# Linear attention with MLPs: triangular score matrix in 64x64 tiles, and the next chunk's scores beside a chunk's last stage

### Which function is being tuned?

```python
B, H, S, D = 4, 8, 768, 48          # x is then (3072, 384), d_ff 2048
for t in range(S):
    cur = np.einsum('bhd,bhe->bhde', u[None] * kt, vt)
    y[:, :, t] = np.einsum('bhd,bhde->bhe', rt, state + cur)
    state = wt[:, :, :, None] * state + np.einsum('bhd,bhe->bhde', kt, vt)
x = y.transpose(0, 2, 1, 3).reshape(B * S, H * D)
h = x @ w_in                        # first MLP
g = np.where(h >= 1, h, np.where(h <= -1, 0, (h + 1) ** 2 / 4))
x = g @ w_out
h = x @ w_in2                       # second MLP
return (h / (1 + np.exp(-1.702 * h))) @ w_out2
```

### Which lines change?

The 128x128 score matrix of a head is taken as four quarters of 64x64. The quarter in which all is masked is no longer computed nor used: the keys' earlier half meets all 128 queries (two quarters, on and beside the diagonal, written to two places), the later half only the later 64. Heads of pairs 2 and 3 have their two token halves swapped in the inputs and in the decayed keys, and the product of the keys and the decays is made in two instructions for that. The values' part is split likewise, by halves of tokens, in `begin` and `finish`. The mask and the own terms are put differently: VectorE writes the own terms times the identity (`place_own`), and a predicated copy puts the visible scores of the diagonal quarters over it (`same_scores`); ScalarE copies the full quarters (`cross_scores`). From chunk 4 on (`beside`) the scores of chunk c + 1 are computed in one group with the finish of chunk c, with the update of the state behind them, and the transposes of a chunk's keys come at 0.75 of its steps, behind its scores instead of ahead of them. The queries, the own sums and a load move to match. Besides, the programs of the engines stand in one block: each engine reads the flag at the end of its own program, in place of a common read after the block.

```diff
+HC = C // 2
+LATE_FIRST = (2, 3)
+CROSSED = (1, 2)
+IN_TURN = (0, 1, 3, 2)
+BESIDE_FROM = 4
+def beside(c):
+    return c >= BESIDE_FROM
+def transpose_step(c):
+    return between(c, 0.75 if beside(c) else 0.19)
+def cross_step(c):
+    return FINISH[c - 1] + 2 if beside(c) else between(c, 0.38) + 1
+def place_step(c):
+    return FINISH[c - 1] + 2 if beside(c) else between(c, 0.5)
+def same_step(c):
+    return FINISH[c - 1] + 2 if beside(c) else between(c, 0.65)
+def queries_step(c):
+    return between(c - 1, 0.75) if beside(c) else FINISH[c - 1]
+def half(j, n):
+    return HEADS[1 - n if j in LATE_FIRST else n]
+def own_half(j, hh):
+    return 1 - hh if j in LATE_FIRST else hh
 def out_rows(j, hh):
-    return HEADS[hh if j < 2 else 1 - hh]
+    return HEADS[1 - hh if j in CROSSED else hh]
...
                 def scores(c):
...
+                    if beside(c):
+                        wait_result(pe, c - 2)
+                        wait(pe, k_nat_ready, kept(c))
...
-                        for j in range(NJ):
-                            cols = slice(j * C, (j + 1) * C)
+                    for n in range(2):
+                        for j in IN_TURN:
                             for hh, rows in enumerate(HEADS):
-                                last = nc.tensor.matmul(a_banks[hh][:, cols], k_dec[b][rows, cols],
-                                                        r_dec[b][rows, cols], start=True, stop=True)
+                                to, at = half(j, n), j * C + n * HC
+                                keys = k_dec[b][rows, j * C + to.start:j * C + to.stop]
+                                if n == 0:
+                                    out_ps = blocks(att_ps, to, same_at(hh, j), (cross_at(hh, j) - same_at(hh, j), 2), (1, HC))
+                                    asked = blocks(r_dec[b], rows, j * C, (HC, 2), (1, HC))
+                                else:
+                                    out_ps = att_ps[to, same_at(hh, j):same_at(hh, j) + HC]
+                                    asked = r_dec[b][rows, at:at + HC]
+                                last = nc.tensor.matmul(out_ps, keys, asked, start=True, stop=True, skip_group_check=True)
...
+                def add_values(c, j, hh, n, start, to=None):
+                    h, rows, tokens = 2 * j + hh, out_rows(j, hh), half(j, n)
+                    if n == 0:
+                        weighed = blocks(a_sb, tokens, a_same_at(hh, j), (a_cross_at(hh, j) - a_same_at(hh, j), 2), (1, HC))
+                    else:
+                        weighed = a_sb[tokens, a_same_at(hh, j):a_same_at(hh, j) + HC]
...
+                    y = y.rearrange("p (n c) -> p n c", n=2) if n == 0 else y[:, HC:C]
+                    return nc.tensor.matmul(y, v, weighed, start=start, stop=True, skip_group_check=True)
...
                                     elif stage == "finish":
-                                        finish(c)
+                                    if c + 1 < CHUNKS and beside(c + 1):
+                                        scores(c + 1)
                                         if keeps(c):
-                                            update(c)
+                                            update(c, True)
+                                        wait(pe, aa_done, c + 2)
+                                        begin(c)
+                                    else:
+                                        begin(c)
+                                        if keeps(c):
+                                            update(c, False)
+                                    finish(c)
...
-                    def scores(c):
-                        wait(dve, aa_done, c + 1)
-                        wait(dve, masks_made, 2)
-                        for hh in range(2):
-                            nc.vector.tensor_tensor(pairs(a_banks[hh][:, :]), pairs(a_banks[hh][:, :]),
-                                                    before[:, :, :].to_broadcast([P, NJ, C]), ALU.mult).then_inc(a_masked, 1)
...
+                def place_own(c):
...
+                    ids = blocks(ident_half, WHOLE, 0, (0, 2), (0, NJ), (1, HC))
+                    sums = blocks(own, WHOLE, 0, (NJ, 2), (1, NJ), (0, HC))
+                    nc.vector.tensor_tensor(blocks(a_sb, WHOLE, 0, (NT, 2), (HC, NJ), (1, HC)), ids, sums,
+                                            ALU.mult).then_inc(own_placed, 1)
+                def same_scores(c):
...
+                    seen_by = blocks(before_half, WHOLE, 0, (0, 2), (0, NJ), (1, HC)).bitcast(I32)
+                    nc.vector.copy_predicated(blocks(a_sb, WHOLE, 0, (NT, 2), (HC, NJ), (1, HC)), seen_by,
+                                              blocks(att_ps, WHOLE, 0, (same_at(1, 0), 2), (HC, NJ), (1, HC))).then_inc(a_ready, 1)
+                def cross_scores(c):
...
+                    nc.scalar.activation(blocks(a_sb, WHOLE, a_cross_at(0, 0), (NT, 2), (1, 2 * HC)),
+                                         blocks(att_ps, WHOLE, cross_at(0, 0), (cross_at(1, 0) - cross_at(0, 0), 2), (1, 2 * HC)),
+                                         ACT.Copy).then_inc(cross_done, 1)
...
-        bad = nc.values_load(w_flag[0:1, 0:1], min_val=-P, max_val=0)
-        with nc.If(bad != 0):
-            general_attention()
-            program(chunked=False)
+            @block.tensor
+            def _(pe):
+                main.pe(pe)
+                pe.wait_ge(flag_set, 1)
+                bad = pe.value_load(w_flag[0:1, 0:1], min_val=-P, max_val=0)
+                with pe.If(bad != 0):
...
```

More of the change, by code:

```diff
@@ L52, with sync, scalar, vector @@
 RAW_TILES = 1
+BESIDE_FROM = 4
+class EnginePrograms:
+    def sync(self, f):
+        self.sp = f
+    def scalar(self, f):
+        self.act = f
+    def vector(self, f):
+        self.dve = f
+    def tensor(self, f):
+        self.pe = f
+    def gpsimd(self, f):
+        self.pool = f
 def main_tiles():
@@ L95, in kept, with blocks @@
     return c - c // CPB
+def half(j, n):
+    return HEADS[1 - n if j in LATE_FIRST else n]
+def own_half(j, hh):
+    return 1 - hh if j in LATE_FIRST else hh
 def out_rows(j, hh):
-    return HEADS[hh if j < 2 else 1 - hh]
-def value_order(c):
-    return (KC, 0, 1, 2) if c == 0 else range(NJ)
+    return HEADS[1 - hh if j in CROSSED else hh]
+def blocks(t, rows, at, *dims):
+    row = t[:, :].ap[0][0]
+    return bass.AP(t[:, :].tensor, rows.start * row + at, [[row, rows.stop - rows.start], *map(list, dims)])
 def restarts(c):
@@ L165, in build @@
         state_sum = sb("state_sum", [P, NJ, HP])
-        ident = sb("ident", [P, P])
-        before = sb("before", [P, 1, C])
+        ident = sb("ident", [P, P + HC])
+        before = k_nat[:, 0:C]
+        ident_half = sb("ident_half", [P, HC])
+        before_half = sb("before_half", [P, HC])
         restart = sb("restart", [P, NJ, CW], BF16)
@@ L182, in build, with same_at, cross_at, a_same_at @@
         x_ps = [att_ps[:, n * 512:(n + 1) * 512] for n in range(3)]
-        a_banks, y_bank, u_bank = (x_ps[2], x_ps[0]), att_ps[:, 768:1280], att_ps[:, 1280:1536]
+        WHOLE = slice(0, P)
+        def same_at(hh, j):
+            return (0, 1152)[hh] + j * HC
+        def cross_at(hh, j):
+            return (384, 1408)[hh] + j % 2 * HC
+        def a_same_at(hh, j):
+            return hh * NT + j * HC
+        def a_cross_at(hh, j):
+            return hh * NT + 256 + j % 2 * HC
+        def y_part(j, rows):
+            return att_ps[rows, 256 * (j + 1):256 * (j + 1) + C]
+        def u_part(j, rows):
+            return att_ps[rows, (640, 704, 896, 960)[j]:(640, 704, 896, 960)[j] + HP]
+        def y_parts(n):
+            return blocks(att_ps, WHOLE, 256, (256, n), (1, C))
         def nc_sem(name):
@@ new lines, in program, with _, load_rkw, load_v @@
+            block = EnginePrograms()
+            block.flag_set, block.stored, block.all_stored = flag_set, stored, 16 * (stores[-1] - 1 + KC)
+            @block.sync
+            def _(sp):
+                def load_rkw(c):
+                    wait(sp, r_dec_done, c - 1)
+                    wait(sp, k_dec_done, 2 * (c - 1))
+                    wait(sp, prod_done, c - 1)
+                    sp.dma_start(rkw[c % 2][:, :], rkw_in[c]).then_inc(rkw_loaded[c % 2], 16)
+                def load_v(c):
+                    wait(sp, y_done, c - 1)
+                    wait(sp, u_done, kept(c - 1))
+                    wait(sp, own_done, c - 1)
+                    sp.dma_start(vv[c % 2][:, :], v_in[c]).then_inc(v_loaded[c % 2], 16)
+                def load_slot(n):
+                    if n >= FS:
+                        wait(sp, down_done, last1 * FS + n - FS + 1)
+                    sp.dma_start(w_raw[:, n % FS, :], weights_in[n]).then_inc(w_loaded[n % FS], 16)
+                def move_last_pair(c):
+                    t = tile_of[c]
+                    wait_result(sp, c)
+                    for rows in HEADS:
```

(154 more changed lines are left out.)

1336 lines of the change are left out of this document (643 added, 693 removed).

### Where does the old version spend its time?

How to read it: one execution, slowest core, us unless ns; L and a number is a source line. 1 busy time by engine, 2 the same in 40 slices (tenths; PEclk the granted TensorE clock), 3 DMA queues, 4 the chain that set the end, 5 groups by cost and what they waited for, 6 DMA issues and landing times.

```text
span 918.0 us, 14517 instructions
## 1 busy us (share of the span) xinstructions
PE 898.2 (98%) x5456; PEld 769.2 (84%) x5456; DVE 505.9 (55%) x894; ACT 419.2 (46%) x792; POOL 120.8 (13%) x99
## 2 busy tenths in 40 slices
PE   7899999999999999999999999999999999999996
PEld 4798999999999788888888888888888888888885
DVE  6889776776786767665355643343333333343332
ACT  3666655555545554544466642332332332333322
POOL 4534221111221121110012200000000000000000
PEclk9999999999999999999999999999999999999998
DMA  9542332322423422310053410200200200200001
GB/s 359 226 128 85 108 114 69 94 69 83 146 68 98 133 68 68 103 35 5 6 156 102 127 29 1 69 0 1 70 1 1 69 1 1 69 1 0 35 1 38
DMA packets 37533, 65.06 MB, mean 71 GB/s; under 512 B 2960, under 2 KB 26064, under 8 KB 37456
## 3 DMA queue, kind: packets, MB, share of 16 engines
q1 hardware_dynamic: 37456, 64.07, 21.5%
HBM read 52.36 MB, written 9.44 MB: 67 GB/s over the span
## 4 chain that ended last, share of the span: by engine, by line
PE 90%; DVE 1%; ACT 0%; issue 0%; DVEq 0%; ACTq 0%
PE acc L986 42%; PE hid L959 41%; PE att L894 2%; PE att L927 2%; PE att L911 1%; PE att L941 1%; PE att L880 1%; DVE g_lo L780 0%; DVE att L704 0%; DVE act_r L770 0%; DVE suffix L669 0%; DVE w_raw_r L748 0%; ACT squares L551 0%; ACT x_r L574 0%; ACT acc_out L654 0%
## 5 line engine op out<-in xcount | busy, mean ns | idle before, releaser
L959 PE MATMUL hid<-x_r,w_hi 128*128 128x512 f32 (+2 forms) x1248 | 357.3, 368 | 0.0
L959 PEld LDWEIGHTS hid<-x_r,w_hi 128*128 128x128 f32 x1248 | 228.9, 188 | 33.5
L986 PE MATMUL acc<-g_hi,w_hi 128*128 128x512 f32 (+2 forms) x624 | 236.0, 378 | 0.7 <-DVE g_lo L780 0.7
L986 PE MATMUL acc<-g_hi,w_raw_r 128*128 128x512 f32 (+2 forms) x624 | 230.1, 369 | 0.0
L986 PE MATMUL acc<-g_lo,w_hi 128*128 128x512 f32 (+2 forms) x624 | 230.0, 369 | 0.0
L959 PE MATMUL hid<-x_r,w_raw_r 128*128 128x512 f32 (+2 forms) x624 | 229.9, 368 | 0.0
L780 DVE TENSOR_TENSOR g_lo<-act_r,g_hi 128x512 fp32r<-128x512 f32 (+2 forms) x208 | 142.4, 685 | 67.8 <-PE acc L986 56.7
L581 ACT ACTIVATE g_hi<-act_r 128x512 fp32r<-128x512 f32 (+2 forms) x208 | 122.8, 590 | 115.3 <-DVE act_r L774 65.9
L774 DVE TENSOR_TENSOR act_r<-hid,act_r 128x512 f32<-128x512 f32 x96 | 66.4, 692 | 176.2 <-ACT act_r L607 176.2
L602 ACT ACTIVATE act_c<-hid,one_half 128x384 f32<-128x384 f32 (+3 forms) x123 | 72.4, 588 | 157.6 <-PE hid L959 148.1
L607 ACT ACTIVATE act_r<-hid 128x512 f32<-128x512 f32 x96 | 57.4, 598 | 189.7 <-PE hid L959 189.6
(11 more groups left out here) (76 smaller groups left out, 551.2 us busy)
## 6 DMA issues: line engine op xcount, KB each, us to landing
rkw<-in_rkw SPq DMA_DIRECT2D x23, 770.5 KB, 4.4
vv<-in_v SPq DMA_DIRECT2D x24, 640.0 KB, 3.9
w_raw<-in_weights SPq DMA_DIRECT2D x32, 384.0 KB, 5.3
x_scratch<-acc_out SPq DMA_DIRECT2D x24, 192.0 KB, 2.5
rkw<-x_scratch SPq DMA_DIRECT2D x24, 192.0 KB, 3.7
out<-acc_out SPq DMA_DIRECT2D x5, 768.0 KB, 3.7
x_r<-x_r SPq DMA_DIRECT2D x46, 48.0 KB, 2.3
out<-acc_out SPq DMA_DIRECT2D x3, 256.0 KB, 2.1
```

Of the source, the lines that this page charges most:

```text
L959: last = nc.tensor.matmul(h, w, x[:, kc, part, 0:t.width], start=kc == 0 and n == 0, stop=kc == KC - 1 and n == 2)
L986: last = nc.tensor.matmul(acc, w, g[:, f % WR, 0:t.width], start=f == 0 and n == 0, stop=f == FS - 1 and n == 2)
```

### What were the times without the change?

| | before |
|---|---|
| median of 3 runs | 918.06 us (916.48 to 919.52) |
| profiled execution, its own time | 919.81 us |
| its span | 918.0 us |
| TensorE busy | 898.2 us (98%) |
| VectorE busy | 505.9 us (55%) |
| ScalarE busy | 419.2 us (46%) |
| GpSimd busy | 120.8 us (13%) |
| chain that ended last | PE 90% of the span; att lines 7% of it |
| stores of the last tile, issue to landing | 2.1 us (median) |

### What was expected?

The prediction took VectorE to set the pace before 100 us and TensorE, busy almost without a break, from there on. Its terms: 918 - 6 - 3 = 909 us; predicted 909.5 us, range 903 to 918.

### What happened to the run time?

The kernel needs nearly the same time, 0.34% more.

| | before | after |
|---|---|---|
| median on the same chip | 917.46 us (7 runs) | 921.0 us (7 runs, 918.77 to 921.78) |
| ratio | | 1.0034, 95% interval 1.0019 to 1.0049 |
| profiled execution, its own time | 919.81 us | 921.78 us |
| its span | 918.0 us | 920.0 us |
| TensorE busy | 898.2 us | 892.4 us |

The account below looks back on a forecast made before the run.

Parts of the forecast that it names:

- 6 us from a relieved VectorE up to 86 us: Chunks before 86 us, where VectorE's chain holds TensorE: half of 13 us saved, with the returning clock, -6 us.
- nothing on TensorE: TensorE's scores and values in smaller instructions, one change of shape saved: about nothing over 19 chunks, 2 us either way.
- 3 us at the end: Tail after the last store: each engine reads the flag behind its own work, 3 us off.
- the 13 us: VectorE's work saved in about five chunks before 86 us, at 2.7 us less a chunk.
- The price of a mask operation: VectorE, each chunk: mask (two of 692 ns) and eight 342 ns sums go, 4.1 us; two mask-wide operations come, about 1.4 us.
- one change of shape: TensorE, scores put beside the last stage: one change of shape saved, about 0.2 us.
- The named way to the slower side: TensorE's small tiles don't overlap: 48 ns each, 0.8 us more a chunk, 18 us over 23 chunks, 925 us; slower 0.11.

Follow-up runs that it names:

- both edits: Kernel after with transposed keys of chunks 1 to 3 in a free accumulator bank and queries of chunks 4 and 5 one step earlier: 918.19 us, ratio 1.0013.

### Why was the prediction wrong?

I forecast 909.5 us, range 903 to 918, as 6 us from a relieved VectorE up to 86 us, nothing on TensorE, and 3 us at the end; measured were 921.0 us, 0.34% slower than before.

- **The step that failed: the gain of 6 us up to 86 us.** I took half of the 13 us by which VectorE's work shrinks up to there, with the clock that comes back. The saving was read off VectorE's busy share, and the new waits that the change brings were put at nothing. The first three chunks did give 3.7 us by the end of chunk 2. Then 12.7 us were lost up to chunk 6, so that TensorE was 9.0 us behind the kernel before. From 34 to 118 us VectorE was busy 63.45 us instead of 74.04, and TensorE stood still 13.3 us instead of 5.35.
- **Main cause of the slowdown, shown by undoing it: the transposed keys share their places in PSUM with the result.** TensorE's transposes wait for VectorE to read the result of the chunk before, 1.25 and 2.81 us, and TensorE's granted clock is 0.50 from 49 to 54 us, behind the second stop. With the transposed keys of chunks 1 to 3 alone in a free bank the kernel took 917.5 us (ratio to before 0.9997, after it was 1.0034), and all of the slowdown was gone. With no chunk's scores beside the last stage of the one before, and so with the transposes early in every chunk, transposes waited for the result six times, 10.4 us, and the kernel took 923.31 us. In the kernel after the transposes from chunk 4 on come late in the chunk, when the result has long been read, and none of them waits for it.
- **Why the forecast gain didn't come even then: VectorE's operations became longer and stand in one queue.** The decayed queries now come while GpSimd works on the same chunk's products. Their product took 1105 instead of 777 ns, their scan 1502 instead of 1259. With GpSimd's two products cut to an eighth of their columns, the kernel after took 914.69 us (0.9963) and the kernel before 915.45 us (0.9971): the gap of 0.34% closed, about 4 us more for the one than for the other. With the transposed keys in a free bank as well it was 911.47 us. That GpSimd's products cost the new schedule more is shown; that they do it by longer operations of VectorE alone is not. TensorE's waits for the result, the queries and g_lo (the low part of the MLP's activations, which VectorE writes) fell only from 12.8 to 10.8 us by that edit, and the mean granted clock rose from 0.9944 to 0.9980, which is worth up to 3.3 us. Both causes are of the size of the whole slowdown, which is possible because gains of the change (the first chunks, the cheaper scores, the end) stand against them.
- **The price of a mask operation was counted twice in part.** I took 4.1 us a chunk for the old mask and sums from mean durations; their busy time over 24 chunks is 82.7 us, 3.45 us a chunk, since neighbours overlap. The new two took 748 and 725 ns, so 2.0 us a chunk were saved and not 2.7; of the 47 us in all, the longer queries (13.7 us) and g_lo (9.2 us) took half back, and VectorE's total fell by 24.2 us. Of the 13.7 us, 9.0 lie behind 235 us, where TensorE waits for VectorE nowhere.
- **TensorE's work: about nothing was forecast, and a little came back.** I took 0.1 us a chunk more for the scores in small tiles, 0.1 us more for the values, and 0.2 us less for one change of shape. The scores fell from 1.09 to 0.91 us, and the values rose from 0.93 to 1.10 us. With state and update the four groups of a chunk took 3.11 us instead of 3.18, and 0.28 us a chunk came back between chunks 15 and 22, all in all. The named way to the slower side, small tiles that don't overlap, did not happen; the time ended on that side for another reason. (Its sum was off as well: 909 and 18 us are 927, not 925.) The 32 score instructions take 0.91 us, 28 ns from one to the next for 96 columns in the mean, where 16 larger ones of 128 columns took 68 ns each. The page "TensorEngine Tiling (Array Packing)" of the Trainium skill, section "Key Properties", says that different tiles load and multiply in parallel; the trace agrees with it by these numbers.
- **The end was sized rightly.** I took 3 us for the flag read by each engine behind its own work: from TensorE's last matmul to the end of the span it was 8.8 us and is 5.95 us, 2.85 us less. No run has the new end without the rest.

Left open: the waits for g_lo, 4.4 us from 34 to 118 us and 0.7 us before. They are 1.5 us where no chunk's scores stand beside the last stage of the one before, but there the transposes wait; that order with the transposed keys in a free bank was not run, so what the new order is worth by itself stays unknown. Moving the queries of two chunks one step earlier, alone 919.14 us and with the keys in a free bank 918.19 us, showed that one wait goes and another comes; an order of VectorE's queue that avoids both was not tried.

### What carries over to other kernels?

A change that relieves a busy engine can still make the bottleneck wait longer for it: read from the diff which buffers now share a place, who must have read the one before the other is written, and how far back in its engine's queue that read stands. Count a freed engine's gain only after asking which other engine now runs beside its moved operations, and what a short stop costs in clock. When a wait is taken away and the time stays, look for the next wait on the same queue before calling the first harmless.

### What did the runs show of the hardware?

- Matmuls in 64x64 parts of TensorE overlap even where four in a row go to the same half of the output: 32 score instructions, half of 128 and half of 64 columns, in 0.91 us, 28 ns each, against 68 ns for each of the 16 larger ones (64x128, 128 columns).
- VectorE's query operations and GpSimd's operations slow each other where they overlap: a scan of 1.23 us took 2.88 us beside GpSimd's split of the weights and a product, a product of 0.69 us took 2.12 us beside the split, and GpSimd's product of 1.0 us took 1.91 us.
- Stops of 2.8 and 2.0 us on TensorE went with some microseconds at the lower clock (0.50 from 49 to 54 us, 0.62 on average from 78 to 82 us); the kernel before had such a stretch too (2.0 us of stop up to 44.67 us, 0.60 on average from 44 to 48 us). Other stops of the same length did not: behind one of 2.50 us up to 39.72 us the clock is 1.00 from 40 to 48 us, and in the trace with both edits, with stops of 2.46 and 2.22 us, it is 1.00 from 20 to 90 us.
- One step of the schedule for one VectorE stage, 0.75 to 0.6, cost about 27 us (947.9 us against 921.0), with 25.2 us of waits for g_lo behind it in the queue, where there were 4.7 us.
